# Second expert layers on 28 packed pairs of 64-token halves, first layers on 31 blocks of 128 tokens

## The diff under test

The first layers stay as they were, on 31 blocks of 128 tokens, though with two PSUM buffers for the turned rows and for the hidden rows. The ReLU now writes each block as two halves of 64 tokens into a ring of twelve half slots; the slot comes from a table, and a half that is empty in its expert's last block is overwritten by the next expert's first half. The second layers run on 28 pairs of halves (56 halves is the bound for any routing). The two halves of a pair can have different experts: the first takes columns 0 to 63 of the array with weights from w2_sb, the second columns 64 to 127 with weights that VectorE copies for each pair into w2_low, one buffer. The second layer of pair q comes behind first layer q + 5, in the first blocks behind every other one. The last two passes follow each other. The loops of this stage are unrolled, and VectorE makes the tables of halves, ring slots and positions.

```diff
+HP = 64
+NHALF = (2 * TOKENS + E * HP) // HP
+NPAIR = NHALF // 2
+RING = 12
+LAG = 5
...
-        hiddenT = at("hiddenT", [P, 2, FT, P], F32, cursor[0] - 2 * FT * P * 4)
...
+        ring = place("ring", [P, RING, FT, HP])
+        w2_low = place("w2_low", [P, FT, DM])
...
+        def behind(b):
+            if b <= 2 * LAG - 2:
+                return b // 2 - 1 if b % 2 == 0 and b >= 2 else None
+            return b - LAG
+        def complete(q):
+            return min(2 * q + 1, q + LAG - 1, NBLK - 1)
...
+            w2_behind = {2: 4, 4: 5, 5: 6, 6: 7}
             for b in range(2, 14):
                 sp.wait_ge(b_hidden, 2 * (b - 1) + R)
                 load_w1(b, b % 2)
-                if b + 2 < E:
-                    load_w2(b + 2)
+                if b in w2_behind:
+                    load_w2(w2_behind[b])
...
+            def relu(b):
+                act.wait_ge(b_relu, 2 * b + R)
+                if b >= LAG + 1:
+                    act.wait_ge(b_y, done(b - LAG - 1))
+                slots_b = [act.value_load(ring_slot[0:1, k, ds(b, 1)], min_val=0, max_val=RING - 1) for k in range(2)]
                 for n in range(2):
                     act.wait_ge(b_hidden, 2 * b + n + 1 + R)
-                    act.activation(hiddenT[:, u, 4 * n:4 * n + 4],
-                                   ps_a[:, n].rearrange("p (k s) -> p k s", s=P), ACT.Relu
-                                   ).then_inc(b_relu, 1)
+                    for k in range(2):
+                        part = ps_hidden[b % 2][:, n].rearrange("p (f s) -> p f s", s=P)[:, :, k * HP:(k + 1) * HP]
+                        last = act.activation(ring[:, ds(slots_b[k], 1), 4 * n:4 * n + 4], part.unsqueeze(1), ACT.Relu)
+                    last.then_inc(b_relu, 1)
...
+            def keep_y(q):
+                if q == NPAIR - BLANK:
+                    act.wait_ge(y_blank, 16)
+                copy_y(q, q % 2, q // 2)
+            act.wait_ge(ring_ready, 2)
+            for b in range(NBLK):
+                relu(b)
+                if b >= 3 and behind(b - 1) is not None:
+                    keep_y(behind(b - 1))
+            keep_y(behind(NBLK - 1))
+            for q in range(NPAIR - 2, NPAIR):
+                keep_y(q)
...
+            step(dve.tensor_scalar(nh_i[:], ps_y[:, 0:E], 1.0 / HP, 0.498, ALU.mult, ALU.add))
+            step(dve.tensor_scalar(nh[:], nh_i[:], 1.0, None, ALU.max))
+            dve.tensor_tensor_scan(cumh[:], ones[:, 0:E], nh[:], 0.0, ALU.mult, ALU.add).then_inc(halves_ready, 1)
...
+            step(dve.scalar_tensor_tensor(out=first_half[:], in0=iota_b, scalar=2.0, in1=slot_a[:],
+                                          op0=ALU.mult, op1=ALU.subtract))
...
+            def copy_xT(b, u, turned, ready, src):
+                dve.wait_ge(turned, done(b))
+                for n in range(2):
+                    dve.tensor_copy(xT[64 * n:64 * n + 64, u, 2], src[0:64, 2 * P:3 * P])
+                dve.tensor_copy(xT[:, u, 0:2], src[:, 0:2 * P].rearrange("p (k s) -> p k s", s=P)).then_inc(ready, 1)
+            def copy_block(b):
+                copy_xT(b, b % 2, b_turned, b_xT, turn_banks[b % 2])
+            def copy_w2(q):
+                dve.wait_ge(b_y, done(q - 1))
+                ex = dve.value_load(half_expert[0:1, 2 * q + 1:2 * q + 2], min_val=0, max_val=E - 1)
+                dve.tensor_copy(w2_low[:].rearrange("p k n -> p (k n)"),
+                                w2_sb[:, ds(ex, 1)].rearrange("p o k n -> p (o k n)")).then_inc(w2_copied, 1)
...
+            copy_block(0)
+            copy_block(1)
+            dve.wait_ge(halves_ready, 1)
+            step(dve.tensor_tensor(cmp_h[:], cumh[:].unsqueeze(1).broadcast_to([P, NHALF, E]),
+                                   iota_h[:].unsqueeze(2).broadcast_to([P, NHALF, E]), ALU.is_le))
+            step(dve.tensor_reduce(eh[:], cmp_h[:], AX, ALU.add))
+            step(dve.tensor_scalar(eh[:], eh[:], float(E - 1), None, ALU.min))
+            dve.tensor_copy(half_expert[:], eh[:]).then_inc(halves_ready, 1)
+            dve.wait_ge(halves_ready, 2)
+            for ex in range(2):
+                dve.wait_ge(w2_in[ex], 16)
+            copy_w2(0)
...
+            for b in range(1, NBLK):
+                if b + 2 < NBLK:
+                    copy_block(b + 2)
+                q = behind(b)
+                if q is not None:
+                    if q + 1 < E // 2:
+                        for ex in range(2 * q + 2, 2 * q + 4):
+                            dve.wait_ge(w2_in[ex], 16)
+                    copy_w2(q + 1)
+            copy_w2(NPAIR - 1)
...
-            def turn_block(b, u, turn):
-                pe.wait_ge(gathered[u], 16 * turn + 16)
-                pe.wait_ge(b_xT, done(b - 1))
-                turn_rows(xg[:, u], b_turned)
-            def expert_of(b):
-                return pe.value_load(block_expert[0:1, ds(b, 1)], min_val=0, max_val=E - 1)
-            def first_layer(b, u, turn):
-                pe.wait_ge(w1_in[u], 48 * turn + 48)
+            def turn_block(b):
+                pe.wait_ge(gathered[b % 2], 16 * (b // 2) + 16)
+                if b >= 2:
+                    pe.wait_ge(b_xT, done(b - 2))
+                turn_rows(xg[:, b % 2], turn_banks[b % 2], b_turned)
+            def first_layer(b):
+                u = b % 2
+                ps = ps_hidden[u]
+                pe.wait_ge(w1_in[u], 48 * (b // 2) + 48)
                 pe.wait_ge(b_xT, done(b))
-                pe.wait_ge(b_relu, 2 * (b - 1) + 2 + R)
+                if b >= 2:
+                    pe.wait_ge(b_relu, 2 * (b - 2) + 2 + R)
...
-            def second_layer(b, u):
-                e = expert_of(b)
-                pe.wait_ge(b_ysb, done(b - 1))
+            def second_layer(q):
+                first, second = 2 * q % RING, (2 * q + 1) % RING
+                e = pe.value_load(half_expert[0:1, 2 * q:2 * q + 1], min_val=0, max_val=E - 1)
+                if q < E // 2:
+                    for ex in range(2 * q + 2):
+                        pe.wait_ge(w2_in[ex], 16)
+                pe.wait_ge(w2_copied, q + 1)
+                pe.wait_ge(b_ysb, done(q - 1))
+                pe.wait_ge(b_relu, 2 * complete(q) + 2 + R)
                 for k in range(FT):
-                    if k % 4 == 0:
-                        pe.wait_ge(b_relu, 2 * b + k // 4 + 1 + R)
                     w = w2_sb[:, ds(e, 1), k]
-                    last = pe.matmul(ps_y[:, 0:DM], hiddenT[:, u, k], w.rearrange("p o n -> p (o n)"),
+                    pe.matmul(ps_y[0:HP, 0:DM], ring[:, first, k], w.rearrange("p o n -> p (o n)"),
+                              start=(k == 0), stop=(k == FT - 1))
+                    last = pe.matmul(ps_y[HP:P, 0:DM], ring[:, second, k], w2_low[:, k],
                                      start=(k == 0), stop=(k == FT - 1))
                 last.then_inc(b_y, 1)
...
+            turn_block(0)
+            turn_block(1)
+            for b in range(NBLK):
+                first_layer(b)
+                if b + 2 < NBLK:
+                    turn_block(b + 2)
+                if b == 2:
+                    pe.wait_ge(halves_ready, 2)
+                if behind(b) is not None:
+                    second_layer(behind(b))
+            for q in range(NPAIR - 2, NPAIR):
+                second_layer(q)
```

More of the change, by code:

```diff
@@ L91, in build @@
         y_needed = place("y_needed", [P, B], I32)
+        half_expert = place("half_expert", [P, NHALF], I32)
+        ring_slot = place("ring_slot", [P, 2, NBLK], I32)
         stats = place("stats", [P, 16])
@@ L96, in build @@
         seg = place("seg", [P, E, NT])
-        iota_b = place("iota_b", [P, NBLK])
+        iota_h = place("iota_h", [P, NHALF])
+        iota_b = iota_h[:, 0:NBLK]
         iota_bn = place("iota_bn", [P, NBLK, NN], F16)
@@ L121, in build @@
         need_f = place("need_f", [P, B])
+        need_i = place("need_i", [P, 1], I32)
+        nh_i = place("nh_i", [P, E], I32)
+        nh = place("nh", [P, E])
+        cumh = place("cumh", [P, E])
+        hs = place("hs", [P, E])
+        odd = place("odd", [P, E])
+        moved = place("moved", [P, E])
+        odd_b = place("odd_b", [P, NBLK, E])
+        first_half = place("first_half", [P, NBLK])
+        turn_i = place("turn_i", [P, NBLK], I32)
+        slot_a = place("slot_a", [P, NBLK])
+        wrap = place("wrap", [P, NBLK])
+        cmp_h = place("cmp_h", [P, NHALF, E])
+        eh = place("eh", [P, NHALF])
         stage = cursor[0]
         xg = place("xg", [P, 2, DM])
-        xT = place("xT", [P, 3, P])
+        xT = place("xT", [P, 2, 3, P])
         h_sb = place("h_sb", [P, F])
         hT = place("hT", [P, FT, P])
-        hiddenT = at("hiddenT", [P, 2, FT, P], F32, cursor[0] - 2 * FT * P * 4)
         y_sb = place("y_sb", [P, 2, DM])
@@ L135, in build @@
         win_sb = place("win_sb", [P, WK])
+        ring = place("ring", [P, RING, FT, HP])
+        w2_low = place("w2_low", [P, FT, DM])
+        assert cursor[0] <= 229344, cursor[0]
```

(115 more changed lines are left out.)

## The computation

```python
def _moe_ref(x, w_gate, w_noise, noise, w1, w2):          # x 1536 x 320, w1 8 x 320 x 1024, w2 8 x 1024 x 320
    logits = x @ w_gate
    noisy_logits = logits + np.log1p(np.exp(x @ w_noise)) * noise
    top2 = np.argpartition(-noisy_logits, 2, axis=1)[:, :2]
    ...                                                   # top2_w: softmax over the two
    for e in range(E):
        for k in range(2):
            mask = top2[:, k] == e
            h = np.maximum(x[mask] @ w1[e], 0.0)          # first layer
            out[mask] += top2_w[mask, k, None] * (h @ w2[e])   # second layer

def _moe2_ref(x, w_in, w_out, g_ln):
    h = x @ w_in                                          # 320 -> 1024
    ...                                                   # h * softmax(h), then normalised over 1024
    return (ln @ w_out).astype(np.float32)                # 1024 -> 320
```

## The kernel as it stood

| | before |
|---|---|
| median of 3 runs | 529.58 us |
| the profiled execution, its own time | 530.39 us |
| its span in the trace | 528.3 us |
| TensorE (PE) matmuls, busy | 514.1 us (97%) |
| TensorE weight loads (PEld), busy | 404.4 us (77%) |
| VectorE (DVE) busy | 175.9 us (33%) |
| ScalarE (ACT) busy | 140.7 us (27%) |
| GpSimd (POOL) busy | 100.6 us (19%) |
| chain that ended last, TensorE's share | 95% |
| second layer of the experts (line 1200), matmuls | 138.7 us, 496 records |
| first layer of the experts (lines 1183 and 1187), matmuls | 36.0 and 119.0 us, 496 and 992 records |

### Its profile

The page is one execution under the profiler, slowest core; times in us unless marked ns, Lnnn a source line. Parts: engine busy times, 40 slices in busy tenths (PEclk is TensorE's granted clock), DMA queues, the critical chain, the costliest instruction groups (busy, mean ns, idle before and its releaser), DMA issues.

```text
span 528.3 us, 10000 instructions
## 1 busy us (share of the span) xinstructions
PE 514.1 (97%) x3523; PEld 404.4 (77%) x3524; DVE 175.9 (33%) x461; ACT 140.7 (27%) x313; POOL 100.6 (19%) x133
## 2 busy tenths in 40 slices
PE   8999998899999999999999999999998999999997
PEld 7999988878888788887887878878873555655655
DVE  4566666510101001001010010100313766666763
ACT  3767741011112111121111111211111233233241
POOL 3477710210101101001010010102102123213000
PEclk9999998999999999999999999999999999999999
DMA  4999818899966687745546455365402011111001
GB/s 137 269 300 277 249 36 284 278 344 344 306 222 204 209 290 255 231 134 182 190 131 222 143 163 209 124 216 181 138 25 63 25 50 57 42 50 46 31 12 37
DMA packets 42950, 88.59 MB, mean 168 GB/s; under 512 B 4908, under 2 KB 24268, under 8 KB 42924
## 3 DMA queue, kind: packets, MB, share of 16 engines
q1 hardware_dynamic: 35062, 74.02, 43.5%
q0 software_dynamic: 2640, 9.01, 5.5%
q10 hardware_dynamic: 5222, 5.20, 3.1%
HBM read 77.52 MB, written 10.70 MB: 167 GB/s over the span
## 4 chain that ended last, share of the span: by engine, by line
PE 95%; DVE 3%; issue 1%; ACT 0%; POOL 0%; DVEq 0%; ACTq 0%; POOLq 0%
PE ps_y L1200 25%; PE ps_a L1187 22%; PE ps_y L1251 10%; PE ps_a L1183 6%; PE ps_y L1098 4%; PE ps_a L1241 4%; PE ps_lr L1241 3%; PE ps_t L1164 3%; PE ps_a L1055 2%; PE ps_b L1004 2%; PE ps_b L1065 2%; PE ps_b L1260 2%; PE ps_lr L1107 1%; PE ps_a L1238 1%; PE ps_a L1009 1%
## 5 line engine op out<-in xcount | busy, mean ns | idle before, releaser
L1200 PE MATMUL ps_y<-w_sb,hiddenT 128*128 x496 | 138.7, 433 | 0.7 <-ACT y_sb L621 0.7
L1200 PEld LDWEIGHTS ps_y<-w_sb,hiddenT 128*128 128x128 f32 x496 | 91.8, 190 | 35.6 <-issue 1.2
L1187 PE MATMUL ps_a<-xT,w_now 128*128 128x128 f32 x992 | 119.0, 278 | 0.0
L1187 PEld LDWEIGHTS ps_a<-xT,w_now 128*128 128x128 f32 x992 | 113.1, 192 | 3.8
L890 DVE COPY xT<-ps_t 64x128 f32<-64x128 f32 x86 | 24.3, 282 | 269.2 <-PE ps_t L1164 268.6
L496 POOL DMA_INDIRECT xg<-x_dram,token_idx x31 | 29.5, 952 | 256.9 <-PE ps_t L1164 235.4
L612 ACT ACTIVATE hiddenT<-ps_a 128x512 f32<-128x512 f32 x62 | 37.0, 597 | 130.3 <-PE ps_a L1187 130.3
L1251 PE MATMUL ps_y<-wout_sb,hT 128*128 128x320 f32 x192 | 53.8, 433 | 0.9 <-DVE hT L949 0.9
L621 ACT COPY y_sb<-ps_y 128x320 f32<-128x320 f32 x31 | 13.2, 425 | 129.9 <-PE ps_y L1200 129.9
L1251 PEld LDWEIGHTS ps_y<-wout_sb,hT 128*128 128x128 f32 x192 | 35.6, 190 | 15.1 <-issue 1.1
L1183 PEld LDWEIGHTS ps_a<-xT,w_now 64*128 64x128 f32 x496 | 30.1, 187 | 15.5 <-issue 15.5
(11 more groups left out here) (195 smaller groups left out, 488.6 us busy)
## 6 DMA issues: line engine op xcount, KB each, us to landing
w_now<-w SPq DMA_DIRECT2D x31, 1024.0 KB, 5.1
w_sb<-w SPq DMA_DIRECT2D x8, 1280.0 KB, 10.4
w_now<-w SPq DMA_DIRECT2D x62, 128.0 KB, 5.5
y_dram<-y_sb ACTq DMA_DIRECT2D x31, 160.0 KB, 2.3
mb_sb<-m_dram SPq DMA_DIRECT2D x9, 512.0 KB, 7.5
kvo_sb<-kvo SPq DMA_DIRECT2D x12, 324.0 KB
qk_sb<-qk SPq DMA_DIRECT2D x24, 160.0 KB
gate_o<-og SPq DMA_DIRECT2D x12, 160.0 KB, 6.7
```

Source lines behind the costliest of these rows:

```text
L1187: last = pe.matmul(ps_a[:, f // 4, (f % 4) * P:(f % 4 + 1) * P], w1_now[:, u, k * F + f * P:k * F + (f + 1) * P], xT[:, k], start=False, s ...
L1200: last = pe.matmul(ps_y[:, 0:DM], hiddenT[:, u, k], w.rearrange("p o n -> p (o n)"), start=(k == 0), stop=(k == FT - 1))
```

## Expected

The prediction took TensorE's own work to bound the expert stage. Savings of 14.2 us and added costs of 9 us gave 529.6 - 14.2 + 9 = 524.4 us, predicted as 524.5 us, range 517 to 535.

## Timing with the edit

Slower: a run takes 5.8% more time than it did.

The changed kernel takes 560.93 us (median, 555.82 to 562.22) against 529.53 us: a ratio of 1.0575, 95% interval 1.0508 to 1.0642, so slower by 31 us where 5 us less were forecast. Its profiled execution took 560.28 us, with a span of 558.3 us against 528.3.

The account below looks back on a forecast made before the run.

Parts of the forecast that it names:

- TensorE never waits in the expert stage: Expert stage: TensorE's own work sets the time; 5.10 us for first layer and next transposes, 4.40 us for second layer.
- Two halves of the array at the same time: Second-layer pass: two 64-column weight tiles run with full overlap, so a pass still costs 4.40 us.
- The rival named: Second-layer passes: halves overlap incompletely, a pass takes a fifth longer, 25 us in all, near 549 us; slower overall had 0.26.
- 13.2 us saved: Second layers of the expert stage: 28 passes instead of 31, three passes of 4.40 us gone.
- changes of tiling and table arithmetic together: Whole change: changes of tiling and the longer table arithmetic add 1.5 us.
- The end of the stage, 4.5 us: Last three passes: two VectorE weight copies stand open between them, about 1.9 us each, 4.5 us with handshakes.
- Waits for weights in the early blocks, 3 us: Early blocks: weights are wanted sooner while the DMA engines are already full, an estimated 3 us of stalls.
- the wait of 1.16 us ahead of the second block's first layer: Start of the expert stage: this TensorE wait goes, saving about 1 us.

## Review

### Why the prediction was wrong

The forecast was 524.5 us (517 to 535), the measured time 560.93 us.

**The main cause, which the sum did not have: where ScalarE copies a result out.** The forecast argued that TensorE never waits in the expert stage, so that its own work sets the time, and carried that over to the changed kernel. But the diff also moves the copy of a finished pass out of PSUM: in ScalarE's program it now stands behind the ReLU of the next block. ScalarE works in order, the ReLU waits for that block's whole first layer, and the next pass needs the same PSUM tile; so from the tenth block on each of 22 passes waits about 0.98 us, 22.3 us in all. This costs the stage 23.8 us, for a block and a pass take 10.69 us instead of 9.64. With this copy alone moved ahead of that ReLU the changed kernel took 535.39 us, 25.5 us less; with the copy alone moved behind the later ReLU in the kernel before, that one took 561.32 us (one run) instead of 529.9. The edit could be read: `keep_y(behind(b - 1))` behind `relu(b)` on ScalarE, against `second_layer(behind(b))` behind `first_layer(b)` on TensorE, is one block late.

**Two halves of the array at the same time: right.** It was argued from 40-column matmuls of an earlier stage, 31 ns each against 41 ns at full width. By these times alone the overlap is a partial one (full overlap would be 20.5 ns), so that the forecast of full overlap went beyond its evidence and was in part lucky. In the changed kernel the two halves' matmuls start within 0.02 us, and a pass takes 4.46 us against 4.40 us. The rival named, halves that overlap only in part and cost 25 us (549 us), lies nearer to the measured time by chance; it is not what happened. The Trainium skill, TensorEngine Tiling (Array Packing), section Tiling Modes, says that tiles of the array can run their weight loads and matmuls in parallel, and that changing the mode drains TensorE. The trace agrees with the first by those 4.46 us; with the second so far as 0.42 to 0.43 us pass between the start of the last transposes and the pass where no wait stands between, against 0.33 us before, though no run here shows that a drain is what takes the 0.09 us.

**13.2 us saved: too much.** Three passes of 4.40 us are gone, but each of the other 28 costs 0.14 us more with the transposes ahead of it (9.64 us a block and pass instead of 9.50, in the kernel with the copy moved), 3.9 us. The net is about 9.3 us. The forecast allowed 1.5 us for changes of tiling and table arithmetic together. The arithmetic cost nothing that shows at the start: with the copy moved and the second block's transposes put back, the first layer began at 101.38 us, where the kernel before began it at 102.23.

**The end of the stage, 4.5 us: right in sum.** The two copies of weights that stand open cost 4.8 us, by two waits of 2.4 us. A copy took 1.49 us, not the 1.9 us estimated, and what stands around it 0.9 us. Two buffers for these weights, with the copy of the result moved, took 4.2 us off (531.20 us), 3.3 us of it by the traces at this place.

**Waits for weights in the early blocks, 3 us: somewhat low, and the start was missed.** Two waits, 4.8 us in all. The start was not in the sum: the second block's transposes stand ahead of the first block's first layer, and TensorE waits 3.46 us for the second gather where before it worked; the first layer starts 2.6 us later. So the wait of 1.16 us ahead of the second block's first layer, which the forecast counted as saved, went at a greater cost. Putting these transposes back, with the copy moved, took 6.2 us off (529.24 us against 535.39). And behind such waits TensorE's matmuls were slower, about 1.6 us in each of three first layers, whose first 3 us had a granted clock of 0.66, 0.58 and 0.60; this too was not in the sum.

Together: -9.3 (passes) - 1.2 (the wait ahead of the second block that went) + 23.8 (the order on ScalarE) + 2.6 (the start) + 4.8 (weights) + 4.8 (clock) + 4.1 (the end, less 0.7 before) = 29.6 us, of the 29.9 us by which the last stage starts later. With the copy moved, the transposes put back and two buffers together, the kernel takes 525.04 us, 4.8 us less than before. That is about what was forecast, but by other terms: the passes give 9.3 us, of which waits for weights take back 2.2, a wait for the third gather 1.4 and the end of the stage 0.9. What the order on ScalarE costs is five times the 4.8 us.

### What to carry to other kernels

Where a change shifts one engine's work by a step, go through the programs of the engines around it: an in-order engine that empties a PSUM tile must do so ahead of anything that waits for the producer's next step, or the producer waits for itself. An engine that is busy for a quarter of the time can so hold up one that is always busy. A wait put down to "issue" may be a semaphore wait whose releaser the profile did not infer: look in the other engines' timelines for what ended just before.

### What the runs showed of the hardware

TensorE's granted clock fell behind some waits. In the changed kernel it was full, 1.00, from 110.5 to 119 us; behind the wait of 2.15 us for weights, which ended at 119 us, the stretch below has 0.58. The columns are the length, then for each of PE, PEld, DVE, ACT and POOL the busy time (with instructions), then the granted clock, DMA share and GB/s.

```profile
110.50:116.00 5.50, 5.50 (x56) 5.18 (x55) 3.72 (x17) 1.32 (x4) 0.95 (x1) 1.00 0.50 157
116.00:119.00 3.00, 0.87 (x8) 0.60 (x7) 1.37 (x5) 0.66 (x2) 0.94 (x1) 1.00 1.04 309
119.00:122.00 3.00, 2.99 (x22) 2.76 (x23) 0.00 (x0) 0.00 (x0) 0.00 (x0) 0.58 1.08 373
```

With the copy moved alone the stretch from 104.3 to 107.5 us, behind a wait of 3.15 us, was granted exactly the lower level, 0.50 or 1.2 GHz:

```profile
104.30:107.50 3.20, 3.20 (x22) 2.59 (x21) 2.49 (x7) 0.00 (x0) 0.94 (x1) 0.50 1.07 336
```

The waits of 0.98 us did not lower it: the changed kernel has 1.00 from 200 to 385 us, with 9% of that time idle. It was not the same in every run: with two buffers for the weights the stretch from 119 to 122 us had 1.00 behind a wait of 2.08 us, so a wait of some 2 us may or may not cost clock as well. The end of the stage shows it too. The first row below is the pass behind the first wait of 2.4 us for w_low with the copy moved and the transposes put back, the second the same place in the changed kernel; the pass at 0.51 took 1.7 us longer.

```profile
384.20:387.20 3.00, 2.99 (x12) 1.56 (x14) 0.00 (x0) 0.00 (x0) 1.63 (x2) 0.51 0.31 82
416.80:419.80 3.00, 2.90 (x22) 1.69 (x24) 0.00 (x0) 0.00 (x0) 1.72 (x2) 1.00 0.30 73
```

The mean granted clock of a run went with its time. With the copy moved and two buffers for the weights, three runs of 527.92 to 529.61 us had 0.994, and seven of 530.89 to 533.05 us had 0.987 to 0.990. The changed kernel's run of 555.82 us had 0.994, its other three, of 560.28 to 562.22 us, 0.985 to 0.988. A difference of 2 or 3 us between two kernels here is therefore read better from the parts of their traces than from their medians.
